# Last dense block of a routed kernel: logits by products of their own, output rows made tile by tile afterwards

## The diff under test

In the last block the products into the output rows are left out of the loop. The inner activations of all 12 slices stay in SBUF (`hh_last`, `hl_last`). The logits of that block come from products of their own, transposed: 32 rows (16 for the high and 16 for the low part of the logit weights) by 512 columns, gathered over the slices in one bank, copied to SBUF (`LT`) and turned back by four small products with `fold`. The rows of x2 of the last block are made behind the loop, tile by tile in the order 0, 2, 3, 1, each copied and stored by itself; tile 0's products are cut into three parts that stand between the routing's steps. The casts of the first expert's weights move behind the loop too. The functions `ranks` and `rank_ps` are not changed.

```diff
-TW = 512; CAP = TW
+TW = 512; CAP = TW; ORDER = (0, 2, 3, 1)
...
+    hh_last = [hh[:, f] for f in range(2)] + [place(f"hh_last{f}", [128, TB], free[2*f-4], F32R)[:] for f in range(2, FT)]
+    hl_last = [hl[:, f] for f in range(2)] + [place(f"hl_last{f}", [128, TB], free[2*f-3], F32R)[:] for f in range(2, FT)]
+    LT = place("LT", [2 * NL2, TB], Map.ACTS); wl2 = place("wl2", [128, FT, 2, NL2], Map.YO + 12288, F32R)
-    W2h = [place("W2h_0", [128, WC], Map.WG, F32R), place("W2h_1", [128, WC], Map.WG + 49152, F32R)]
+    W2h = [place("W2h_0", [128, WC], Map.WG + 49152, F32R), place("W2h_1", [128, WC], Map.WG, F32R)]
...
     def sync(sp):
...
-            store(b)
+            if b + 1 < NB: store(b)
...
+        for i, t in enumerate(ORDER):
+            if i == TT - 1:
+                sp.wait_ge(table_out, 16 * NTILE)
+                sp.dma_start(tab[:, 0], tabd[0]).then_inc(tab_in[0], 16)
+            sp.wait_ge(ot_cp, i + 1)
+            sp.dma_start(x2d[NB-1][:, t], yo[:, t]).then_inc(o_out, 16)
...
     def gpsimd(pool):
...
-                pool.wait_ge(o_out, 16 * NB)
+                pool.wait_ge(o_out, 16 * (NB - 1 + TT))
...
     def scalar(act):
...
-            if 4 <= f < 4 + WP and b + 1 == NB:
-                if f == 4: act.wait_ge(v_mm, n)
-                weights2(0, 0, 0, f - 4)
-        act.wait_ge(l_cp, NB)
-        act.wait_ge(o_out, 16 * (NB - 1))
-        act.activation(yo[:], ops[:, :, 0:DM], ACT.Copy).then_inc(o_cp, 1)
+        act.wait_ge(v_mm, LAST)
+        for a in range(2): weights2(0, 0, 0, a)
         gates(NB - 1)
         chosen(NB - 1)
+        for a in range(2, WP): weights2(0, 0, 0, a)
+        act.wait_ge(o_out, 16 * (NB - 1))
+        for i, t in enumerate(ORDER):
+            act.wait_ge(ot_mm, i + 1)
+            act.activation(yo[:, t], ops[:, t, 0:DM], ACT.Copy).then_inc(ot_cp, 1)
...
     def vector(dve):
...
-            elif 8 <= f < 8 + WP:
-                if f == 8: dve.wait_ge(v_mm, n)
-                weights_low2(0, 0, f - 8, None)
-        logits(NB - 1); choose(NB - 1); select(NB - 1); ranks_out(NB - 1); slots(NB - 1); weigh(NB - 1)
+        dve.wait_ge(lt_mm, 1)
+        dve.tensor_copy(LT[:], ops[0:2*NL2, 1, 0:TB]).then_inc(lt_cp, 1)
+        dve.wait_ge(l_mm, 1)
+        dve.tensor_copy(L[:], gps[:, 1, 0:TT*NL2].rearrange("p (t e) -> p t e", e=NL2)).then_inc(l_cp, 1)
+        dve.wait_ge(l_cp, NB)
+        choose(NB - 1); select(NB - 1); ranks_out(NB - 1); slots(NB - 1); weigh(NB - 1)
+        for a in range(WP): weights_low2(0, 0, a, None)
...
     def tensor(pe):
...
+        def logit(f):
+            pe.wait_ge(hl_done, LAST - FT + f + 1)
...
+            pe.matmul(ops[0:2*NL2, 1, 0:TB], wl2[:, f].rearrange("p l e -> p (l e)"), hh_last[f], start=(f == 0), stop=False, skip_group_check=True)
+            mm = pe.matmul(ops[0:NL2, 1, 0:TB], wl2[:, f, 0], hl_last[f], start=False, stop=(f == FT - 1), skip_group_check=True)
+            if f == FT - 1: mm.then_inc(lt_mm, 1)
+        def rows_last(t, f0, f1):
+            for f in range(f0, f1):
+                for i, (A, lo) in enumerate(((hh_last, 0), (hh_last, 1), (hl_last, 0))):
+                    mm = pe.matmul(ops[:, t, 0:DM], A[f][:, t*128:(t+1)*128], WO[:, f, lo, 0:DM], start=(f == 0 and i == 0), stop=(f == FT - 1 and i == 2))
+            if f1 == FT: mm.then_inc(ot_mm, 1)
...
-            if n > 0: outp(n - 1)
+            if 0 < n <= LAST - FT: outp(n - 1)
+            elif n > 0: logit(f - 1)
             if f == 2 and b > 0: ranks(b - 1)
...
-        outp(LAST - 1)
+        logit(FT - 1)
+        pe.wait_ge(rk_copied, NB - 1)
+        rows_last(0, 0, 4)
+        pe.wait_ge(lt_cp, 1)
+        pe.wait_ge(gs_done, LAST)
+        for t in range(TT):
+            mm = pe.matmul(gps[:, 1, t*NL2:(t+1)*NL2], LT[:, t*128:(t+1)*128], fold, start=True, stop=True)
+        mm.then_inc(l_mm, 1)
+        rows_last(0, 4, 8)
         ranks(NB - 1)
+        rows_last(0, 8, FT)
+        for t in ORDER[1:]: rows_last(t, 0, FT)
```

More of the change, by code:

```diff
@@ L581, in const2 @@
     c = [np.tile(np.arange(NE) - NE, (128, 1)), np.tile(CAP + TW * np.arange(NOVF), (128, 1)), np.tile(np.arange(NOVF), (128, 1)),
-         p[:, None] < p[None], np.ones((128, 128)), np.eye(128)]
+         p[:, None] < p[None], np.ones((128, 128)), np.eye(128), p[:, None] % NL2 == np.arange(NL2)]
     return np.concatenate([np.asarray(a, np.float32) for a in c], 1)
-NC2 = NE + 2 * NOVF + 3 * 128
+NC2 = NE + 2 * NOVF + 3 * 128 + NL2
 def const2i():
@@ L633, in moe @@
     hh = place("hh", [128, 2, TB], Map.ACTS + 10240, F32R); hl = place("hl", [128, 2, TB], Map.ACTS + 14336, F32R)
+    free = [Map.XT + i * 2048 for i in range(6)] + [Map.WG + i * 2048 for i in range(12)] + [Map.XR + i * 2048 for i in range(2)]
+    hh_last = [hh[:, f] for f in range(2)] + [place(f"hh_last{f}", [128, TB], free[2*f-4], F32R)[:] for f in range(2, FT)]
+    hl_last = [hl[:, f] for f in range(2)] + [place(f"hl_last{f}", [128, TB], free[2*f-3], F32R)[:] for f in range(2, FT)]
+    LT = place("LT", [2 * NL2, TB], Map.ACTS); wl2 = place("wl2", [128, FT, 2, NL2], Map.YO + 12288, F32R)
     raw2 = place("raw2", [128, WP, WPC], Map.RAW2)
-    W2h = [place("W2h_0", [128, WC], Map.WG, F32R), place("W2h_1", [128, WC], Map.WG + 49152, F32R)]
+    W2h = [place("W2h_0", [128, WC], Map.WG + 49152, F32R), place("W2h_1", [128, WC], Map.WG, F32R)]
     W2l = [place("W2l_0", [128, WC], Map.WG + 24576, F32R), place("W2l_1", [128, WC], Map.WO, F32R)]
@@ L644, in moe @@
     em8 = c2[:, 0:NE]; thr = c2[:, NE:NE+NOVF]; wnum = c2[:, NE+NOVF:NE+2*NOVF]
-    before = c2[:, NE+2*NOVF:][:, 0:128]; ones = c2[:, NE+2*NOVF:][:, 128:256]; ident = c2[:, NE+2*NOVF:][:, 256:384]
+    before = c2[:, NE+2*NOVF:][:, 0:128]; ones = c2[:, NE+2*NOVF:][:, 128:256]; ident = c2[:, NE+2*NOVF:][:, 256:384]; fold = c2[0:2*NL2, NC2-NL2:NC2]
     gcol = small("gcol", [128, KT]); wr = small("wr", [128, KT, NL2]); pay = small("pay", [128, NTILE, 2], U32); wlogf = place("wlogf", [128, FT, NL2], Map.WG + 30720)
@@ L657, in moe, with high, low @@
     assert top[0] <= Map.YT, top[0]
+    def high(n): return hh_last[n % FT] if n >= LAST - FT else hh[:, n % 2]
+    def low(n): return hl_last[n % FT] if n >= LAST - FT else hl[:, n % 2]
     def rank_ps(b, a0, a1):
@@ L667, in moe @@
     hh_done = sem("hh_done"); hl_done = sem("hl_done"); o_mm = sem("o_mm"); o_cp = sem("o_cp"); l_cp = sem("l_cp"); o_out = sem("o_out")
+    wlog2_cp = sem("wlog2_cp"); lt_mm = sem("lt_mm"); lt_cp = sem("lt_cp"); l_mm = sem("l_mm"); ot_mm = sem("ot_mm"); ot_cp = sem("ot_cp")
     ch = sem("route_step"); diff_ready = sem("diff_ready"); exp_done = sem("exp_done"); sel_ready = sem("sel_ready"); sig_done = sem("sig_done")
@@ L742, in ready @@
                 for a in range(WP): load_expert(n, e, a)
-            sp.wait_ge(table_out, 16 * NTILE)
+            if I(n, 1): return
             if not I(m, 1): sp.wait_ge(y_out[par], m * 16 * TT)
@@ L762, in gpsimd @@
             pool.wait_ge(hh_done, n + 1)
-            pool.tensor_tensor(hl[:, f % 2], hf[:, f % 2], hh[:, f % 2], ALU.subtract).then_inc(hl_done, 1)
+            pool.tensor_tensor(low(n), hf[:, f % 2], high(n), ALU.subtract).then_inc(hl_done, 1)
             if 5 <= f < 5 + TT and b + 1 < NB: xlo(b + 1, f - 5)
@@ L841, in scalar @@
             act.wait_ge(h_done, n + 1)
-            act.activation(hh[:, f % 2], hf[:, f % 2], ACT.Copy).then_inc(hh_done, 1)
+            act.activation(high(n), hf[:, f % 2], ACT.Copy).then_inc(hh_done, 1)
+            if n == 1:
+                act.wait_ge(wlogl_done, 1)
+                act.activation(wl2[:], WO[:, :, :, DM:DL], ACT.Copy).then_inc(wlog2_cp, 1)
             if b == 0 and f + 3 < WPART: weight_high(f + 3)
@@ L1072, in ranks @@
             mm.then_inc(rk_mm, 1)
+        def logit(f):
+            pe.wait_ge(hl_done, LAST - FT + f + 1)
+            if f == 0:
+                pe.wait_ge(wlog2_cp, 1)
+                pe.wait_ge(o_cp, NB - 1)
+                pe.wait_ge(l_cp, NB - 1)
+            pe.matmul(ops[0:2*NL2, 1, 0:TB], wl2[:, f].rearrange("p l e -> p (l e)"), hh_last[f], start=(f == 0), stop=False, skip_group_check=True)
[6 more added lines that the diff above has]
+            if f1 == FT: mm.then_inc(ot_mm, 1)
         pe.wait_ge(c_in, 48)
```

## The computation

```python
# dense MLP, d_model 384, d_ff 1536
xn = x / rms * rms_g
g = xn @ w_gate
x = (silu(g) * (xn @ w_val)) @ w_out
# routed experts, 8 of them, hidden size 1024
logits = x @ w_gate2
e_idx = np.argmax(logits, axis=1)
gate_w = softmax(logits)[arange, e_idx]
eom = sigmoid(x @ w_output_gate)
for e in range(8):
    mask = e_idx == e
    h = np.maximum(x[mask] @ w1[e], 0.0)
    out[mask] = gate_w[mask, None] * eom[mask, e, None] * (h @ w2[e])
```

## The kernel as it stood

| | before |
|---|---|
| median of 3 runs | 1156.16 us (1155.49 to 1161.14) |
| the profiled execution, its own time | 1159.3 us |
| its span in the profile | 1157.4 us |
| mean granted TensorE clock | 0.97 |
| TensorE (PE) busy | 1050.6 us, 91% |
| VectorE (DVE) busy | 595.9 us, 51% |
| ScalarE (ACT) busy | 432.0 us, 37% |
| GpSimd (POOL) busy | 368.8 us, 32% |
| chain that ended last, by engine | PE 84%, issue 5%, DVE 3%, DMA 3%, ACT 2% |

### Its profile

The page is one execution under the profiler, slowest core; times in us unless marked ns, Lnnn a source line. Parts: engine busy times, 40 slices in busy tenths (PEclk is TensorE's granted clock), DMA queues, the critical chain, the costliest instruction groups (busy, mean ns, idle before and its releaser), DMA issues.

```text
span 1157.4 us, 30585 instructions
## 1 busy us (share of the span) xinstructions
PE 1050.6 (91%) x13328; PEld 937.1 (81%) x13328; DVE 595.9 (51%) x1095; ACT 432.0 (37%) x725; POOL 368.8 (32%) x322
## 2 busy tenths in 40 slices
PE   3888898998999899999999999999439999999995
PEld 3788787887898688888888888888428898888884
DVE  6778787886774525426235244253414544444421
ACT  4656665655655422222213222223113333224320
POOL 5433343342232222331422423313331334234221
PEclk9989999998989999999999999999759999999998
DMA  6222332334234203100100100000043442234100
GB/s 177 72 73 73 79 86 73 79 85 144 54 94 132 62 21 136 20 8 28 28 28 8 21 28 1 1 28 1 28 159 114 158 155 89 87 136 160 52 16 25
DMA packets 41458, 81.56 MB, mean 70 GB/s; under 512 B 9239, under 2 KB 29479, under 8 KB 41313
## 3 DMA queue, kind: packets, MB, share of 16 engines
q1 hardware_dynamic: 36464, 68.60, 20.2%
q0 software_dynamic: 4864, 11.04, 2.7%
HBM read 65.43 MB, written 15.95 MB: 70 GB/s over the span
## 4 chain that ended last, share of the span: by engine, by line
PE 84%; issue 5%; DVE 3%; DMA 3%; ACT 2%; POOL 1%; SPq 1%; POOLq 0%; DVEq 0%
PE ops L1065 12%; PE gps L1049 12%; PE vps L1049 12%; PE vps L1129 12%; PE ops L1119 11%; PE gps L419 3%; PE vps L409 3%; PE ops L405 3%; PE vps L405 3%; PE ops L492 2%; PE ops L475 2%; PE ops L466 2%; PE ops L483 1%; PE vps L452 1%; PE gps L1112 1%
## 5 line engine op out<-in xcount | busy, mean ns | idle before, releaser
L763 POOL TENSOR_TENSOR hl<-hf,hh 128x512 fp32r<-128x512 f32 x72 | 97.2, 1349 | 311.2 <-ACT hh L842 311.2
L1049 PE MATMUL vps<-XT,WG 128*128 128x512 f32 x648 | 160.5, 392 | 4.0 <-DVE xt L886 4.0
L1049 PE MATMUL gps<-XT,WG 128*128 128x512 f32 x648 | 162.6, 395 | 1.6 <-POOL XT L752 1.6
L1049 PEld LDWEIGHTS vps<-XT,WG 128*128 128x128 f32 x648 | 122.6, 189 | 30.1 <-issue 4.4
L1049 PEld LDWEIGHTS gps<-XT,WG 128*128 128x128 f32 x648 | 119.4, 188 | 23.1 <-POOL XT L752 1.7
L975 DVE TENSOR_TENSOR gs<-gps,sig 128x512 f32<-128x512 f32 x72 | 49.7, 691 | 161.8 <-ACT sig L835 161.8
L1065 PE MATMUL ops<-WO,hh 128*128 128x400 f32 x576 | 117.4, 345 | 3.0 <-POOL hl L763 3.0
L1065 PEld LDWEIGHTS ops<-WO,hh 128*128 128x128 f32 x576 | 105.4, 188 | 9.9 <-POOL hl L763 4.5
L241 ACT ACTIVATE Tt<-vps 128x512 f16<-128x512 f32 x120 | 71.6, 597 | 110.6 <-PE vps L405 107.6
L842 ACT ACTIVATE hh<-hf 128x512 fp32r<-128x512 f32 x72 | 45.5, 632 | 162.9 <-DVE hf L979 162.9
L1030 DVE SCALAR_TENSOR_TENSOR h2l<-vps,h2h 128x512 fp32r<-128x512 f32 x64 | 44.2, 691 | 114.3 <-ACT h2h L869 114.3
(11 more groups left out here) (155 smaller groups left out, 1999.8 us busy)
## 6 DMA issues: line engine op xcount, KB each, us to landing
raw<-in_w_experts SPq DMA_DIRECT2D x32, 768.0 KB, 5.9
kvraw<-in_k SPq DMA_DIRECT2D x24, 192.0 KB, 2.4
KQ<-in_k_feat SPq DMA_DIRECT2D x24, 192.0 KB, 3.0
KQ<-in_q_feat SPq DMA_DIRECT2D x24, 192.0 KB, 3.5
kvraw<-in_v SPq DMA_DIRECT2D x24, 192.0 KB, 2.7
x<-Y SPq DMA_DIRECT2D x48, 96.0 KB, 2.3
xr<-x SPq DMA_DIRECT2D x24, 192.0 KB, 2.5
x<-yo SPq DMA_DIRECT2D x6, 768.0 KB, 3.5
```

The lines of the kernel that those rows point to most:

```text
L763: pool.tensor_tensor(hl[:, f % 2], hf[:, f % 2], hh[:, f % 2], ALU.subtract).then_inc(hl_done, 1)
L1049: mm = pe.matmul(out, WG[:, f // 4, 2 * lo + which, k*512+(f%4)*128:k*512+(f%4+1)*128], X[:, par, k], start=(k == 0 and i == 0), stop=(k = ...
```

## Measured

Slower: a run takes 16.1% more time than it did.

The kernel after takes 1342.74 us (median of four runs, 1338.46 to 1349.14) against 1156.25 us before; the ratio is 1.1607, with a 95% interval of 1.1549 to 1.1665. It is 186.5 us slower.

What follows compares the result with a forecast made beforehand. The prediction took one serial path between dense part and experts (last row products, routing, slot table, gather) to set the end. From 1156 us it took 10 for an earlier gather and added 117 for two further windows: 1263 us, range 1235 to 1335.

Steps and rivals of the forecast that it cites:

- The main cause: Block 4's rank product, run in block 5: nothing opens its bank anew, so block 3's ranks and totals are added again.
- how many windows: Expert stage: experts 5 and 7 reach 537 rows, over a window's 512, so two further windows open, 117 us.
- a third, of about 61 us: Expert stage: expert 4, near 505 rows, may add a third further window, about 61 us.
- The price of the first two windows: Expert stage, last product to last product: 56 us for the first, some 5 more for the second, 117 us together.
- Its term from the first issue of the gather to full work: Part of a further window's price: gather issue to full expert work, 846.4 to 862.2, 15.9 us.
- The term for the products: Part of a further window's price: its expert products, about 33.4 us of the 56.
- The gain: Between dense part and experts: the gather goes near 836 us instead of 846, worth 10 us.
- The early part: Last block: 0.45 us of logit products replace each row-product group (2.46 us for the last); routing starts about 16 us earlier.

## Looking back

### Why the prediction was right about the cause and outside its range

**The main cause, forecast and shown.** The kernel is 186.5 us slower because three further expert windows run, 189.0 us of the span. The rank product of block 4 sits in 64 columns beside the row sums in the first output bank and starts no sum of its own; it counted on the last block's first row product to open the bank anew. The change took that product out of the loop and left the rank product alone, so ranks and totals of block 3 were added a second time. With the rank product of block 4 made to start a sum, and all else of the change kept, the kernel ran eight windows and took 1153.73 us; the old kernel with the rank product moved ahead of that row product, and nothing else of the change, ran eleven windows and took 1352.12 us. The first of these runs kept the new logits and the second never had them, so they are not the cause. That what was added is block 3's is read from the code: a repeat of block 0, 1 or 2 would open three windows as well. The rows still get places of their own, since block 3's ranks and totals only push block 4's rows further apart, so the fault costs time and no row is lost (worked out from the code). The Trainium skill, PSUM — Partial Sum Buffer, The four PSUM rules, states that a product that opens a group clears the written marks of its whole bank, and that one which does not adds wherever a mark is set; both runs agree with it.

**The step that failed: how many windows.** The prediction put in 117 us for two further windows; three ran and took 189.0 us. It had read the experts' row counts from bytes moved, found some 460 rows for experts 5 and 7 and some 433 for expert 4, added a sixth for the repeated block, and took two windows as the likeliest case, 1263 us, with a third, of about 61 us, as a possibility. The reference's own routing, evaluated on the inputs that it draws (a block takes 128 rows from each of the four sequences), has 452, 451 and 444 rows for experts 4, 5 and 7, and 70, 72 and 79 of them in block 3: counts of 522, 523 and 523, all just over the 512 of a window. The reading was 19 too low for expert 4, and 9 and 16 too high for the others. The view gives whole GB/s, and one GB/s over a 35.3 us stretch is 35 KB, or 23 rows of 1536 bytes, so rounding alone can hide some 11 rows; the 25 KB, or 16 rows, that were taken off for other traffic were a flat guess. So close to the 512 of a window, an error of that size changes the answer by a window.

**The price of the first two windows was too low as well.** The sum would have had 56, 61 and 61 us for three, 178; they took 62.9, 65.0 and 61.0. Its term from the first issue of the gather to full work was 15.9 us, read where the first gather of all runs. It measured 20.6, 19.3 and 15.1: beside the first two gathers a 3.1 MB load of the next window's weights was under way. With that load held back until the gather was done the first two terms came to 16.4 and 15.3 us, and the windows took 57.7, 60.8 and 61.1 us. The gather that the 15.9 us were read from had a load of the same size beside it too, issued 3.4 us ahead of it, against 2.7 and 0.3 us in the two windows; why the load cost more there is open. The term for the products was also short (33.4 against 34.4 to 34.8 us): TensorE begins each further window at the lower clock (0.50 granted in the first 2.6 us of it), and the first 18 products take 6.83 to 7.21 us, against 5.71 in the first window of the kernel before. By the prediction's own terms three windows would have made 1324 us, inside its range of 1235 to 1335. The 11 us that the windows took beyond 178 bring that to the upper end; the smaller gain (2.8 us) and about 5 us outside the sum's terms put the time 8 us above it.

**The gain was forecast as 10 us and was 7.2.** The early part held: logits took 0.46 us a slice instead of 2.19, and the gather was issued 9.4 us earlier, measured from the copy of block 4's rows (85.0 us after it instead of 94.4). Two things took 2.2 us back behind it. The last gather's way to SBUF took 6.58 us instead of 5.59, and the first 18 expert products 6.85 us instead of 5.71. With the rank product made to start a sum, the kernel was faster than the one before by 4.7 us in the medians and by 8.0 us (3.9 to 11.9) in the ratio of the runs, in keeping with the 7.2 us of the traces.

### What to carry to other kernels

A product that starts no sum of its own leans on whatever opened its bank last. When work is moved out of a loop, list what it did besides its result: here the first row product also cleared the bank for another user of it. And when a time jumps, count instructions against the loop structure first: 352 products against 256 showed three windows too many ahead of any duration.

### What the runs showed of the hardware

A gather can take twice as long beside a load. Where the next window's 3.1 MB of weights were under way, the median gather took 8.5 and 8.0 us from issue to landing in the first two further windows; in the third, without a load, 4.3; with the loads held back 4.4, 4.3 and 4.0. The first gather of the kernel before, with a load of the same size issued 3.4 us ahead of it, took 6.4, so the price of a load is not one number. The Trainium skill, DMA: Bandwidth & Descriptors, Issuing engines are not separate DMA queues, says that transfers issued by different engines share the same sixteen DMA engines and interleave; the runs agree, since the gather is issued by GpSimd and the loads by SyncE.

A shorter wait did not bring the clock back earlier. In the kernel after, TensorE's granted clock is at its lower level, 0.50 of 2.4 GHz, when the first expert products begin at 855.4 us, and it rises in the third of these stretches (from and to, length in us, busy us and count of TensorE, its weight loads, VectorE, ScalarE and GpSimd, granted clock, DMA share, GB/s):

```profile
849.00:855.40 6.40, 3.08 (x12) 2.14 (x12) 2.23 (x4) 2.09 (x4) 3.89 (x4) 0.50 0.00 0
855.40:858.00 2.60, 2.56 (x6) 2.08 (x7) 0.00 (x0) 0.00 (x0) 1.91 (x2) 0.50 0.28 64
858.00:862.30 4.30, 4.30 (x14) 3.37 (x14) 1.30 (x2) 1.97 (x2) 1.89 (x2) 0.68 0.54 144
862.30:870.00 7.70, 7.70 (x40) 7.01 (x40) 5.70 (x5) 3.95 (x4) 0.00 (x0) 1.00 0.63 204
```

TensorE had been without work for 13.6 us ahead of the first of these stretches, against some 28 us in the kernel before; there the clock was up sooner:

```profile
862.20:864.80 2.60, 2.58 (x6) 2.10 (x7) 0.00 (x0) 0.00 (x0) 1.91 (x2) 0.50 0.23 67
864.80:868.00 3.20, 3.20 (x15) 2.59 (x15) 0.79 (x2) 2.01 (x3) 1.89 (x2) 0.96 0.56 149
```

Some 1.1 us of the gain went that way (6.85 against 5.71 us for the same 18 products). The run of the kernel after with the rank product starting a sum shows it too (6.86 us); what sets the moment at which the clock rises was not tried.
